# Loading r and k by dimension without their padding rows, in two requests per chunk

## The edit

The load of `krT_raw` takes the 48 rows of each half in a request of its own, and leaves out the padding rows. GpSimd sets the whole tile, both buffers, to zero once at the start; the first load waits for that. As there are two requests per chunk, those who wait for a chunk count to 32 where they counted to 16. `dims` is the list of the two row ranges, 0 to 47 and 64 to 111. The host's layout stays as it is.

```diff
-    s_zeros = sem("zeros_set")
+    s_zeros, s_pads = sem("zeros_set"), sem("pads_set")
...
         def load_krT(n):
+            if n == 0:
+                sp.wait_ge(s_pads, 1)
             if n >= 2:
                 sp.wait_ge(s_kTs, n - 1)
                 sp.wait_ge(s_rTs, n - 1)
-            sp.dma_start(krT_raw[:, n % 2, :, :, :], kr_dims[n]).then_inc(s_krT[n % 2], 16)
+            for rows in dims:
+                sp.dma_start(krT_raw[rows, n % 2, :, :, :], kr_dims[n, rows]).then_inc(s_krT[n % 2], 16)
...
+        nc.gpsimd.memset(krT_raw[:, :, :, :, :], 0.0).then_inc(s_pads, 1)
+        pool.wait_ge(s_pads, 1)
         decay_first(0)
...
         def scale_k_dims(n):
-            dve.wait_ge(s_krT[n % 2], 16 * (n // 2 + 1))
+            dve.wait_ge(s_krT[n % 2], 32 * (n // 2 + 1))
...
         def scale_r_dims(n):
-            dve.wait_ge(s_krT[n % 2], 16 * (n // 2 + 1))
+            dve.wait_ge(s_krT[n % 2], 32 * (n // 2 + 1))
```

## The program it belongs to

```python
state = np.zeros((B, H, D, D))
for t in range(S):
    kt, vt, rt = (k[:, :, t], v[:, :, t], r[:, :, t])
    cur = np.einsum('bhd,bhe->bhde', u[None] * kt, vt)
    y[:, :, t] = np.einsum('bhd,bhde->bhe', rt, state + cur)
    state = w[None, :, :, None] * state + np.einsum('bhd,bhe->bhde', kt, vt)
x = y.transpose(0, 2, 1, 3).reshape(B * S, H * D)
h = (x @ w1) * (x @ w2) @ w3          # 384 -> 1024 -> 1024
x = h @ w_out                         # 1024 -> 384
h = x @ w_in                          # 384 -> 2048
out = (h * np.cos(h)) @ w_out2        # 2048 -> 384
```

## Where the time went without the edit

| what | value |
| --- | --- |
| median of 3 runs | 788.01 us (787.43 to 788.25) |
| profiled execution, its own time | 788.06 us |
| its span in the trace | 786.6 us |
| TensorE matmul busy | 781.4 us (99%) |
| VectorE, ScalarE, GpSimd busy | 428.1, 376.6, 349.8 us |
| granted TensorE clock | 0.999 of full speed |
| chain that ended last | PE 99% |
| loads of `krT_raw` | 24 of 512 KB, median 4.4 us from issue to landing |

### Profiler output for the unedited kernel

How to read it: one execution, slowest core, us unless ns; L and a number is a source line. 1 busy time by engine, 2 the same in 40 slices (tenths; PEclk the granted TensorE clock), 3 DMA queues, 4 the chain that set the end, 5 groups by cost and what they waited for, 6 DMA issues and landing times.

```text
span 786.6 us, 15802 instructions
## 1 busy us (share of the span) xinstructions
PE 781.4 (99%) x6500; PEld 673.1 (86%) x6500; DVE 428.1 (54%) x640; ACT 376.6 (48%) x648; POOL 349.8 (44%) x278
## 2 busy tenths in 40 slices
PE   9999999999999999999999999999999999999998
PEld 5999999888998889988888888888888888888886
DVE  7998655444545433123388555546554555554553
ACT  4634222222222213224467666656665665665664
POOL 2648666555656652221134444324333342433432
PEclk9999999999999999999999999999999999999999
DMA  8775354342434321202221010000001001001001
GB/s 337 268 245 174 91 152 147 97 138 78 140 105 145 90 87 33 71 20 61 62 80 41 1 41 0 1 30 12 1 1 40 1 1 40 1 1 40 1 1 40
DMA packets 47626, 57.32 MB, mean 73 GB/s; under 512 B 21825, under 2 KB 34242, under 8 KB 47554
## 3 DMA queue, kind: packets, MB, share of 16 engines
q1 hardware_dynamic: 34914, 45.83, 18.1%
q10 hardware_dynamic: 12640, 10.49, 4.2%
HBM read 46.86 MB, written 9.44 MB: 72 GB/s over the span
## 4 chain that ended last, share of the span: by engine, by line
PE 99%; ACT 0%; DVE 0%; issue 0%
PE p_h L1184 25%; PE p_acc L1184 13%; PE p_a L1184 13%; PE p_b L1184 13%; PE p_out L1429 8%; PE p_out L1426 8%; PE p_out L1425 8%; PE p_s L1208 2%; PE p_y L1224 2%; PE p_y L1220 1%; PE p_acc L1356 1%; PE p_acc L1348 1%; PE p_acc L1342 1%; PE p_acc L1345 1%; PE p_kv L1212 1%; PE p_b L1363 0%
## 5 line engine op out<-in xcount | busy, mean ns | idle before, releaser
L634 POOL TENSOR_TENSOR g_l<-g,g_h 128x512 fp32r<-128x512 f32 x96 | 150.4, 1566 | 241.1 <-ACT g_h L831 241.1
L498 POOL TENSOR_TENSOR g_l<-g,g_h 128x384 fp32r<-128x384 f32 (+1 forms) x56 | 70.8, 1265 | 132.2 <-ACT g_h L678 132.1
L1133 DVE TENSOR_TENSOR g<-angle,p_h 128x512 f32<-128x512 f32 x96 | 65.8, 686 | 108.8 <-ACT angle L840 108.8
L1426 PE MATMUL p_out<-g_h,wq_h 128*128 128x512 f32 x288 | 112.0, 389 | 0.0
L1184 PE MATMUL p_h<-y_h,wi_l 128*128 128x512 f32 x288 | 112.0, 389 | 0.0
L1184 PE MATMUL p_h<-y_l,wi_h 128*128 128x512 f32 x288 | 112.0, 389 | 0.0
L1184 PE MATMUL p_h<-y_h,wi_h 128*128 128x512 f32 x288 | 112.0, 389 | 0.0
L1425 PE MATMUL p_out<-g_h,wq_l 128*128 128x512 f32 x288 | 112.0, 389 | 0.0
L982 DVE TENSOR_TENSOR g<-g,p_b 128x384 f32<-128x384 f32 (+1 forms) x56 | 34.2, 610 | 113.9 <-PE p_b L1184 112.8
L831 ACT CAST g_h<-g 128x512 fp32r<-128x512 f32 x96 | 59.7, 622 | 66.9 <-PE p_out L1429 40.8
L673 ACT COPY g<-p_a 128x384 f32<-128x384 f32 (+1 forms) x56 | 29.4, 526 | 117.6 <-PE p_a L1184 114.8
(11 more groups left out here) (128 smaller groups left out, 1636.3 us busy)
## 6 DMA issues: line engine op xcount, KB each, us to landing
krT_raw<-in_kr_dims SPq DMA_DIRECT2D x24, 512.0 KB, 4.4
kr_raw<-in_kr_tokens SPq DMA_DIRECT2D x24, 384.0 KB, 4.9
v_raw<-in_v_tokens SPq DMA_DIRECT2D x24, 192.0 KB, 5.0
x_raw<-y_transposed SPq DMA_DIRECT2D x24, 192.0 KB, 2.5
out<-out_sb SPq DMA_DIRECT2D x17, 256.0 KB, 2.0
stage_b<-in_moe_w_in SPq DMA_DIRECT2D x8, 384.0 KB, 3.0
stage_b<-in_moe_w_out SPq DMA_DIRECT2D x8, 384.0 KB, 3.0
stage_a<-in_moe_w ACTq DMA_DIRECT2D x6, 384.0 KB, 5.4
```

The costliest lines, as they stand in the source:

```text
L498: nc.gpsimd.tensor_tensor(g1_l[:, n % 2, cols], g1[:, n % 2, cols], g1_h[:, n % 2, cols].bitcast(F32), ALU.subtract).then_inc(s_gl, 1)
L634: nc.gpsimd.tensor_tensor(g2_l[:, par, :], g2[:, par, :], g2_h[:, par, :].bitcast(F32), ALU.subtract).then_inc(s_g2l, 1)
L1133: nc.vector.tensor_tensor(g2[:, n % 2, :], angle[:, n % 2, :], p_h[n % 4][:, :], ALU.mult).then_inc(s_g2, 1)
L1426: mm(bank[t][:, :], wq_h[:, f, cols], g2_h[:, f % 2, :], start=False, stop=False)
```

## Expected

The prediction took TensorE to bound the kernel where the change acts, with the loads hidden behind matmul work. It summed 788.0 - 0.0, less perhaps 0.1 us for the prologue's lighter traffic, to 787.9 us, range 787.0 to 788.9.

## On the chip

New time over old: 1.0053, so slower.

The changed kernel took 792.95 us, the median of 13 runs (788.16 to 795.06), against 788.24 us (787.41 to 789.61) for the kernel before: a ratio of 1.0053, with a 95% interval of 1.0042 to 1.0065. It is slower by about 4.7 us. The profiled execution took 792.95 us itself, so its trace can stand for the median.

A forecast was written before the change was run, and what follows sets the result against it.

The forecast's parts named there:

- lighter traffic at the start: In the prologue, fewer bytes loaded were to save perhaps 0.1 us, the only term beside a path sum of 0.
- the smaller transfer: Loads of r and k by dimension: a quarter less to load, giving back part of the about 0.43 us delay.
- the extra issue: On SyncE's queue: 24 more issues, each putting the loads queued behind it about 0.43 us later.
- later chunks are loaded well ahead: Loads of r and k after the first chunk: claimed to come early enough, with no wait shown.
- 3.5 us of slack: First chunk's scaled tiles: ready by 13.61 us, first attention burst at 17.15 us, leaving room for some tenths of shift.
- The clearing on GpSimd: Raw tile at the start: estimated 2.2 us, ending near 4.7 us, before the first load's issue at 7.02 us.
- the way to slower that the prediction named: SyncE's queue: 24 issues at 0.43 us hold back y, 10.3 us, giving 798.3 us; slower by over 0.2%: chance 0.10.

## Looking back

### Why the prediction was wrong

**The main cause.** The prediction was 787.9 us (787.0 to 788.9); the kernel went from 788.24 to 792.95 us. Each of the two new requests writes to one half of the partitions only, and while such requests are moved the rate falls to 210 to 250 GB/s where it had been near 400. From 5 to 30 us, where the DMA engines were busy without a gap, this delayed the loads behind them until TensorE had to wait. A kernel with two requests per chunk of 64 rows, one for each half, took 797.11 us (788.66 us for the kernel before, beside it); with two requests of 64 rows, one on the even and one on the odd partitions, it took 789.31 us (788.31 us).

**The step that failed.** The prediction set the change on the path to the end at 0, less 0.1 us for lighter traffic at the start, and had the smaller transfer give back part of what the extra issue cost: it took fewer bytes for less time on the DMA engines. The bytes of these loads did fall by a quarter, but from 5 to 30 us the rate fell from 383 to 314 GB/s with the DMA engines as busy as before, and the total moved in that stretch went from 9.57 to 7.84 MB, more than the 0.5 MB that the four early chunks save. The term that was set at a gain of 0.1 us was a loss of 4.7 us.

A later stretch, where the loads of one chunk stand alone, shows the rate more plainly. The view of DMA of the changed kernel from 125 to 131 us, in slices of 0.15 us, and under it the rate of the kernel before from 120.4 to 126.4 us, which begins as shortly before its load:

```profile
DMA  0000022599999979988858779989887999632111
GB/s 0 0 0 0 7 75 61 133 317 365 287 437 413 444 191 191 191 109 157 239 143 184 150 164 212 171 253 307 287 328 317 379 389 379 236 113 92 41 51 51
...
GB/s 0 0 0 0 75 218 236 300 434 236 331 191 246 273 300 300 382 410 348 389 355 328 355 369 328 410 379 379 369 266 236 123 92 51 31 0 0 0 0 0
```

Twelve slices in the middle (the 15th to the 26th) have a mean of 175 GB/s with the engines mostly at 0.7 or more; the same slices before have 356 GB/s. Here nobody waits for it, and with a quarter fewer bytes the loads land no later: from 120 to 280 us those of r and k by tokens, queued right behind, had a median of 4.6 us from issue to landing, against 4.9 us before. With the two requests of 48 rows from the fifth chunk on only, the kernel took 788.20 us against 788.66 us.

The Trainium skill, "SBUF — State Buffer", section "Door 1: The DMA port swizzle", states that partitions 0 to 63 reach only 8 of the 16 ports by which DMA writes, and 64 to 127 the other 8, with about 218 GB/s as the limit for 8 ports and 436 for all. The trace agrees: 210 to 250 GB/s in the dips beside other loads, near 400 elsewhere. No run here sees the ports themselves; that they are the mechanism is the page's word. What is measured is that neighbouring rows in one half are slow, and that as many rows spread over both halves are not; neighbouring rows across both halves were not run.

**Slack read from the absence of waits.** The prediction said that later chunks are loaded well ahead because no wait was shown, and gave 3.5 us of slack to the first chunk's scaled tiles. That slack held: the tiles came 2.1 us later and the first burst did not wait. But a load further back in the same queue lost more than it had to spare. The second chunk's `v` landed at about 19.4 us for a burst at 24.0 us, 4.6 us ahead. In the changed kernel it was issued 0.7 us later and took 6.5 us longer from there to its landing, so it came 7.2 us later, at about 26.6 us, and TensorE idled for 2.27 us before that burst. The sum should have asked what the full DMA engines do to everything queued behind, not only when the changed load lands.

**Where the 4.7 us lie.** In the trace of the changed kernel TensorE idles 0.77 us for a tile of `w3`, 2.27 us before the first burst with outputs, and 0.3 us before a later one. After the wait of 2.27 us the granted clock falls to 0.50 of full speed, and the work up to the next burst takes 9.32 us instead of 7.68 us. Together that is 5.0 us, and the matmuls had begun 0.23 us earlier (5.28 instead of 5.51 us), which gives the 4.8 us between the spans. Not every execution pays in the same way. Two of the 13 runs of the changed kernel had a granted clock of 1.000 over the whole span and still took 792.10 and 792.20 us, so their loss lies almost wholly in waits. The changed kernel's runs spread from 788.16 to 795.06 us, those of before from 787.41 to 789.61 us.

**What was right.** The clearing on GpSimd is off the path: it took 1.80 us (2.2 us estimated), ended at 3.91 us, and alone gave 788.77 us against 788.66 us. The extra issues cost little: two requests per chunk cut by tensor, with all 128 partitions in each, took 789.13 us against 788.66 us, an interval of -0.02% to +0.17%. So the way to slower that the prediction named, the issues holding back the stores and returns of y at up to 10.3 us, is not what happened.

**When it happened.** The loss is made by the first four chunks: the two requests of 48 rows there alone gave 792.88 us against 788.31 us, and in the other twenty alone 788.20 us against 788.66 us.

### What to carry to other kernels

Before splitting a load by partitions, or leaving rows out, look at which partitions each request reaches: two requests that each stay in one half can take longer than one with padding in it, as they did here while other loads were queued. Where the DMA engines are busy without a gap, judge a changed load by what it does to all the loads queued behind it; that none of them is waited for now says little about how much later they may land. Read the rate beside the busy share: a share that stays full while the GB/s fall is a transfer that got slower, not one that got bigger.

### What was not expected of the hardware

Every second row is nearly as good as all of them. Requests of 64 rows on every second partition kept 371 GB/s from 5 to 30 us, and 64 neighbouring rows in one half 329 GB/s, with dips to 210. The Trainium skill, "SBUF — State Buffer", section "Can I just issue two DMAs to hit both halves?", says that the only way to all 16 ports is one transfer over all 128 partitions; the run with even and odd partitions (789.31 us, against 797.11 us with one request for each half) goes against that sentence as far as time and rate can tell (no run sees the ports) and decides here, while the section's main point, that two requests for the two halves don't make up for each other, is what the changed kernel shows.

After an idle time of 2.27 us TensorE took 1.64 us more for the work up to the next burst, with the granted clock at 0.79, 0.50 and 0.86 in the three stretches of 2 us that followed.
